# Last layer of an attention, expert and MLP kernel: six groups of three token tiles in place of nine groups of two

## The edit

Groups become three tiles wide (384 tokens) and there are six. A block is 128 hidden features by 384 tokens (128x384 in a bank of its own), 16 blocks a group, 96 in all; up is 12 matmuls of 384 columns, down 9 of 512. The elementwise instructions are the same ones on 384 columns. There are two x2T, for even and odd groups, the odd one in memory that attention's output no longer needs; the rows of the next group are turned a tile at a time in blocks 8, 10 and 12, through one PSUM bank, and split there. Output copies are released bank by bank, stored one at a time in blocks 4, 6 and 8; they lie where raw weights lay. The token numbers are read where they are kept, without a second copy. The first group's first tile is loaded by ScalarE's queue, the other two by SyncE's, ahead of the input weights. The late weight splits come after blocks 3 and 6. All loops of the layer are unrolled. In VectorE's step a wait for its own last result is moved behind `low_gT`; nothing else there changes.

```diff
-    GT = 2
+    GT = 3
     NG = TILES // GT
     GW = GT * P
-    NB = FF // 512 * GT
-    FPB = 512 // GW
+    NB = FFC
+    TURN_AT = (8, 10, 12)
+    STORE_AT = (4, 6, 8)
...
+        x2T_odd = at_once([("x2T_odd", [P, 2, DC, GW], F32R)])[0]
...
-        x2T = sb("x2T", [P, 2, DC, GW], F32R)
-        th = sb("th", [P, 2, 512])
-        gT = sb("gT", [P, 2, 2, 512], F32R)
-        h_sq = sb("h_sq", [P, 2, 512])
-        is_large = x_sb[:, :, :].rearrange("p t d -> p (t d)")[:, CHUNKS * CHUNK:CHUNKS * CHUNK + 2 * 512] \
-            .rearrange("p (b n) -> p b n", b=2)
-        poly = sb("poly", [P, 2, 512])
+        x2T_even = sb("x2T_even", [P, 2, DC, GW], F32R)
+        th = sb("th", [P, 2, GW])
+        sb("h_sb_rest", [P, F - 2 * GW])
+        gT = sb("gT", [P, 2, 2, GW], F32R)
+        sb("hT_rest", [P, 2 * F - 4 * GW])
+        h_sq = sb("h_sq", [P, 2, GW])
+        poly = sb("poly", [P, 2, GW])
+        x_flat = x_sb[:, :, :].rearrange("p t d -> p (t d)")
+        is_large = x_flat[:, CHUNKS * CHUNK:CHUNKS * CHUNK + 2 * GW].rearrange("p (b n) -> p b n", b=2)
+        x2T = (x2T_even, x2T_odd)
+        y2 = x_flat[:, 2 * CHUNK:2 * CHUNK + GT * DM].rearrange("p (t d) -> p t d", t=GT)
...
-            return ps[:, b % 4, :]
-
-        def x2T_bank(half):
-            return ps[:, 4 + half, :]
+            return ps[:, b % 4, 0:GW]
+
+        FIRST_TURNS = (4, 5, 7)
+        TURNS = 4
+
+        def x2_bank(g, j):
+            return ps[:, FIRST_TURNS[j] if g == 0 else TURNS, :]
 
         def out_bank(j):
-            return ps[:, 6 + j, :]
-
-        def x2T_half(part, half):
-            return x2T[:, part, half * 2:half * 2 + 2, :].rearrange("p c n -> p (c n)")
+            return ps[:, 5 + j, :]
+
+        def x2T_of(g, part, j):
+            return x2T[g % 2][:, part, :, j * P:(j + 1) * P]
+
+        def by_chunks(x):
+            return x.rearrange("p (c n) -> p c n", c=DC)
...
-        SPLIT_AFTER = {2: 2, 5: 3}
+        SPLIT_AFTER = {3: 2, 6: 3}
...
+                if e == E - 1 and q == CHUNKS - 1:
+                    sp.wait_ge(xs_trans, PICKED)
+                    sp.wait_ge(y_stored, 16 * stored_for(0))
+                    sp.dma_start(xs2[:, 1:GT, 0:YW], ranked[:, 1:GT, 0:YW]).then_inc(x2_landed, 16)
...
-            def store_out(g):
-                pool.wait_ge(tokens_ready, g + 1)
-                for j in range(GT):
-                    pool.wait_ge(o_ready, GT * g + j + 1)
-                    pool.indirect_dma_start(
-                        out=out[:, :], out_offset=bass.IndirectOffsetOnAxis(ap=token_now[:, j:j + 1], axis=0),
-                        in_=y2[:, j, :], in_offset=None).then_inc(o_stored, 16)
-
-            for b in range(NB):
-                inner_terms(0, b, first=True)
-            for g in range(1, NG):
+            def store_out(t):
+                pool.wait_ge(tokens_kept, t // GT + 1)
+                pool.wait_ge(o_ready, t + 1)
+                pool.indirect_dma_start(
+                    out=out[:, :], out_offset=bass.IndirectOffsetOnAxis(ap=token_u[:, t:t + 1], axis=0),
+                    in_=y2[:, t % GT, :], in_offset=None).then_inc(o_stored, 16)
+
+            for g in range(NG):
                 for b in range(NB):
                     inner_terms(g, b)
-                    if b == STORE_AT:
-                        store_out(g - 1)
-            store_out(NG - 1)
+                    if g and b in STORE_AT:
+                        store_out(GT * (g - 1) + STORE_AT.index(b))
+            for j in range(GT):
+                store_out(GT * (NG - 1) + j)
...
-            def mlp_turn_rows(g):
-                pe.wait_ge(x2_landed, 16 * (g + 1))
-                for half in range(2):
-                    for c in range(2):
-                        for j in range(GT):
-                            mm = pe.transpose(x2T_bank(half)[:, c * GW + j * P:c * GW + (j + 1) * P],
-                                              xs2[:, j, (2 * half + c) * P:(2 * half + c + 1) * P], ident[:, :])
-                    mm.then_inc(x2_trans, 1)
+            def mlp_turn_rows(g, j):
+                pe.wait_ge(x2_landed, x2_landings(g))
+                if g:
+                    pe.wait_ge(x2T_ready, GT * g + j)
+                for c in range(DC):
+                    mm = pe.transpose(x2_bank(g, j)[:, c * P:(c + 1) * P], xs2[:, j, c * P:(c + 1) * P], ident[:, :])
+                mm.then_inc(x2_trans, 1)
 
             def mlp_up(g, b):
-
                 if b == 0:
-                    pe.wait_ge(x2T_ready, 2 * g + 2)
-                for fc in range(FPB):
-                    for c in range(DC):
-                        for pw, px in PASSES:
-                            at = in_ring(E % 2, pw, c * FF + (b * FPB + fc) * P)
-                            mm = pe.matmul(hid(b)[:, fc * GW:(fc + 1) * GW], ring[:, at:at + P], x2T[:, px, c, :],
-                                           start=(c == 0 and px + pw == 0), stop=(c == DC - 1 and pw == 1))
+                    pe.wait_ge(x2T_ready, GT * (g + 1))
+                for c in range(DC):
+                    for pw, px in PASSES:
+                        at = in_ring(E % 2, pw, c * FF + b * P)
+                        mm = pe.matmul(hid(b), ring[:, at:at + P], x2T[g % 2][:, px, c, :],
+                                       start=(c == 0 and px + pw == 0), stop=(c == DC - 1 and pw == 1))
                 mm.then_inc(m_psum, 1)
-            def mlp_down(g, b, first=False):
-                if b == 0 and first:
+            def mlp_down(g, b):
+                if g == 0 and b == 0:
                     pe.wait_ge(y_ready, ITEMS)
-                if b == 0 and not first:
-                    pe.wait_ge(o_ready, GT * g)
-                if b % BPC == 0 and (first or b == NB - BPC):
+                if g == 0 and b % BPC == 0:
                     pe.wait_ge(w_out_ready, b // BPC + 1)
                 pe.wait_ge(gT_ready, NB * g + b + 1)
                 for j in range(GT):
-                    for fc in range(FPB):
-                        for px, pw in PASSES:
-                            at = in_ring((E + 1) % 2, pw, (b * FPB + fc) * DM)
-                            cols = slice(fc * GW + j * P, fc * GW + (j + 1) * P)
-                            mm = pe.matmul(out_bank(j), gT[:, b % 2, px, cols], ring[:, at:at + DM],
-                                           start=(b == 0 and fc == 0 and px + pw == 0),
-                                           stop=(b == NB - 1 and fc == FPB - 1 and px == 1))
-                mm.then_inc(g_used, 1)
-
-            def mlp_group(g, first=False, turn_next=True):
-
+                    if b == 0 and g:
+                        pe.wait_ge(o_ready, GT * (g - 1) + j + 1)
+                    for px, pw in PASSES:
+                        at = in_ring((E + 1) % 2, pw, b * DM)
+                        mm = pe.matmul(out_bank(j), gT[:, b % 2, px, j * P:(j + 1) * P], ring[:, at:at + DM],
+                                       start=(b == 0 and px + pw == 0), stop=(b == NB - 1 and px == 1))
+                    if b == NB - 1:
+                        mm.then_inc(o_psum, 1)
+                if b < NB - 1:
+                    mm.then_inc(g_used, 1)
+
+            def mlp_group(g):
                 for b in range(NB):
-                    if not (first and b < 2):
+                    if not (g == 0 and b < 2):
                         mlp_up(g, b)
-                    if b == NB - 1 and turn_next:
-                        mlp_turn_rows(g + 1)
-                    if not (first and b < LAG):
-                        mlp_down(*block_back(g, b, LAG), first)
+                    if b in TURN_AT and g + 1 < NG:
+                        mlp_turn_rows(g + 1, TURN_AT.index(b))
+                    if not (g == 0 and b < LAG):
+                        mlp_down(*block_back(g, b, LAG))
...
+            def low_x2T(g, j):
+                dve.wait_ge(x2T_high, GT * g + j + 1)
+                low_of(x2T_of(g, 1, j), by_chunks(x2_bank(g, j)), x2T_of(g, 0, j)).then_inc(x2T_ready, 1)
...
-            def mlp_group(g, first=False, turn_next=True, stored=False):
+            def mlp_group(g):
                 for b in range(NB):
-                    if b == 1 and not first:
-                        name_tokens(g - 1, first=not stored)
-                    if b == NB - 1 and turn_next:
-                        low_x2T(g + 1)
-                    subtract_tanh(g, b, None if first and b == 0 else block_back(g, b, 1))
-                    if first and b in SPLIT_AFTER:
+                    subtract_tanh(g, b, None if g == 0 and b == 0 else block_back(g, b, 1))
+                    if g == 0 and b in SPLIT_AFTER:
                         low_w_out(SPLIT_AFTER[b])
-                    if b == NB - 4 and turn_next:
+                    if g + 1 < NG and b == TURN_AT[0] - 1:
                         keep_tokens(g + 1)
+                    if g + 1 < NG and b in TURN_AT:
+                        low_x2T(g + 1, TURN_AT.index(b))
...
```

(68 more changed lines are left out.)

65 lines of the change are left out of this document (28 added, 37 removed).

## What the kernel has to compute

```python
def _moe2_ref(x, w_in, w_out):      # x (2304, 512), w_in (512, 2048), w_out (2048, 512)
    h = x @ w_in
    g = h - np.tanh(h)
    return (g @ w_out).astype(np.float32)
```

## Where the time went without the edit

| what | us |
|---|---|
| median of 3 runs | 1104.46 (1103.8 to 1104.7) |
| the profiled execution | 1104.04 |
| its span, first to last instruction | 1102.2 |
| TensorE busy in the span | 1051.2 (95%) |
| VectorE, GpSimd, ScalarE busy | 669.9, 764.3, 458.9 |

### Its profile

One profiled execution on the slowest core, in us unless ns is written; L12 is line 12 of the kernel. 1 busy time (PEld: TensorE's weight loads), 2 busy tenths in 40 slices (PEclk: granted clock), 3 DMA queues, 4 the chain that ended last, 5 costly groups with the idle time before them and its releaser, 6 DMA issues.

```text
span 1102.2 us, 19688 instructions
## 1 busy us (share of the span) xinstructions
PE 1051.2 (95%) x6484; PEld 878.0 (80%) x6485; DVE 669.9 (61%) x1246; ACT 458.9 (42%) x871; POOL 764.3 (69%) x721
## 2 busy tenths in 40 slices
PE   6999999999984999999999999899999999999997
PEld 5767777677763788888888888799999999999995
DVE  5777777777765132323233226967787777877774
ACT  5777777777752122222222223323333333333332
POOL 5788888666621867967899603867777777777774
PEclk9999999999997899999999999989999999999999
DMA  6453554533491555635555521001000010000000
GB/s 120 126 128 99 155 132 108 141 89 90 121 334 59 198 203 190 194 123 198 190 191 200 177 71 39 20 1 39 13 26 19 19 38 14 24 19 19 19 18 22
DMA packets 100312, 109.82 MB, mean 100 GB/s; under 512 B 64736, under 2 KB 64736, under 8 KB 99744
## 3 DMA queue, kind: packets, MB, share of 16 engines
q1 hardware_dynamic: 84656, 78.89, 24.9%
q10 hardware_dynamic: 12480, 19.99, 5.4%
q0 software_dynamic: 3120, 10.24, 2.5%
HBM read 68.01 MB, written 27.32 MB: 86 GB/s over the span
## 4 chain that ended last, share of the span: by engine, by line
PE 76%; POOL 9%; DVE 6%; issue 5%; ACT 2%; DMA 1%; POOLq 0%; SPq 0%; ACTq 0%; DVEq 0%
PE ps L1075 17%; PE ps L1092 16%; PE ps L1053 12%; PE ps L1031 11%; PE ps L895 5%; PE ps L874 4%; PE ps L860 4%; PE ps L1041 2%; POOL k_low L640 2%; POOL q_dup L628 2%; POOL x_sorted L744 1%; PE ps L881 1%; PE ps L907 1%; POOL thresh L647 1%; PE ps L1020 1%
## 5 line engine op out<-in xcount | busy, mean ns | idle before, releaser
L1075 PEld LDWEIGHTS ps<-x2T,ring 128*128 128x128 f32 x1728 | 218.5, 193 | 11.2 <-DVE x2T L1350 6.1
L1075 PE MATMUL ps<-x2T,ring 128*128 128x256 f32 x1728 | 220.9, 285 | 5.2 <-DVE x2T L1350 5.2
L1092 PE MATMUL ps<-ring,gT 128*128 128x512 f32 x864 | 210.4, 393 | 1.6 <-DVE gT L1350 1.6
L1092 PEld LDWEIGHTS ps<-ring,gT 128*128 128x128 f32 x864 | 157.7, 189 | 32.6 <-issue 1.8
L787 POOL TENSOR_SCALAR x_sb<-h_sq 128x512 f32<-128x512 f32 x72 | 144.7, 2010 | 6.1
L1031 PE MATMUL ps<-ring,xT 128*128 x600 | 143.3, 395 | 0.9 <-DVE xT L1350 0.8
L1053 PE MATMUL ps<-ring,hT 128*128 x600 | 143.0, 394 | 0.8 <-DVE hT L1350 0.8
L784 POOL TENSOR_SCALAR poly<-h_sq 128x512 f32<-128x512 f32 x72 | 49.9, 693 | 132.5 <-ACT h_sq L1666 122.2
L593 POOL TENSOR_TENSOR ring<-x_sb,ring 128x2048 fp32r<-128x2048 f32 x30 | 138.2, 4607 | 2.5
L1161 DVE SCALAR_TENSOR_TENSOR probs<-ps,thresh,probs 128x576 f32<-128x576 f32 x144 | 115.5, 812 | 38.6 <-ACT probs L1513 25.0
L1031 PEld LDWEIGHTS ps<-ring,xT 128*128 128x128 f32 x600 | 111.2, 189 | 23.4 <-issue 1.5
(11 more groups left out here) (176 smaller groups left out, 1493.1 us busy)
## 6 DMA issues: line engine op xcount, KB each, us to landing
x_sb<-in_moe_w_dram SPq DMA_DIRECT2D x26, 1024.0 KB, 6.0
q_dup<-q_dup SPq DMA_DIRECT2D x30, 288.0 KB, 3.7
x_sorted<-y_sb ACTq DMA_DIRECT2D x1, 6425.0 KB, 27.3
y_ranked<-y_sb ACTq DMA_DIRECT2D x25, 256.5 KB, 4.2
xs<-x_sorted ACTq DMA_DIRECT2D x22, 257.0 KB, 2.8
k_hl<-k_low SPq DMA_DIRECT2D x30, 160.0 KB, 2.4
xs<-y_ranked SPq DMA_DIRECT2D x8, 513.0 KB, 3.8
v_in<-in_v_dram SPq DMA_DIRECT2D x32, 128.0 KB, 2.6
```

Of the source, the lines that this page charges most:

```text
L1075: mm = pe.matmul(hid(b)[:, fc * GW:(fc + 1) * GW], ring[:, at:at + P], x2T[:, px, c, :], start=(c == 0 and px + pw == 0), stop=(c == DC - ...
L1092: mm = pe.matmul(out_bank(j), gT[:, b % 2, px, cols], ring[:, at:at + DM], start=(b == 0 and fc == 0 and px + pw == 0), stop=(b == NB - 1 ...
```

## A guess before measuring

The prediction took TensorE's matmuls, start to start, to bound the layer, plus losses at its beginning and end. Its terms, -5.8 - 2.8 + 0.4 = -8.2 us, gave 1096.2 us, range 1091 to 1102.

## Measured

New time over old: 0.9943, so faster.

The changed kernel takes 1098.32 us (median of five runs, 1095.42 to 1099.88) against 1104.46 before: 0.9943 of the time, 95% interval 0.9925 to 0.9961, or 6.1 us less. The same kernel again, on another occasion (e1), took 1099.4 against 1105.02: 0.9947 (0.9934 to 0.9960). The forecast was 1096.2, in a range of 1091 to 1102. The profiled execution took 1097.21 us, its span is 1095.2; that is 6.8 us less than the profiled execution before, where 8.2 were forecast.

The account below looks back on a forecast made before the run.

Parts of the forecast that it names:

- Up and down matmuls: Last layer: 1728 ups of 256 columns become 1152 of 384 at 174.4 ns, -5.8 us; 864 downs unchanged, 0.
- The beginning: Start of the last layer: TensorE loses 6.5 us in place of 9.3 while VectorE is late, -2.8 us.
- Rivals B: Start of the layer: pieces of idle time bring the slow clock once, 1097.5 to 1099 us, chance 0.10.
- E: Start of the layer: the stall stays, or shared bank waits recur in every group; 1099 to 1101 us, chance 0.08.
- Turning: Transposes of the next group's rows: 72 before and after, copies and subtractions unchanged in busy time, 0.
- The end: After the last up: 1.5 us lost waiting for the last block in place of 1.1, +0.4 us.
- Before the layer proper: Work ahead of the layer, where part of the first group's load moves to SyncE's queue: 0.
- Rival A: Up matmuls: 384 columns cost nearly in proportion, 178 to 179.4 ns; 1100.5 to 1102 us, chance 0.10.
- rival C: Every block: VectorE becomes the bound, from a step of 4.24 us; up to 1135 us, chance 0.04.
- the two halves of the change: Last layer: wider blocks, -5.8 us on up matmuls, and rows turned ahead, -2.8 us at the start, simply summed.
- The Trainium skill's 2.5 ns per matmul: Up matmuls: columns / 2.4 GHz plus about 2.5 ns would gain 1.5 us in place of 5.8; the trace row was preferred.
- pieces below 5.18: Start of the layer: the remaining idle pieces, none as long as the earlier 5.18 us wait, were charged no slow clock.

Follow-up runs that it names:

- e5: The changed kernel with tiles turned in blocks 13, 14 and 15 in place of 8, 10 and 12: 1150.6 us, 1.0415 of the kernel before.
- e10: The changed kernel with VectorE's product and last subtraction reading th in SBUF in place of h in PSUM: 1109.1 us, one run.
- e3: The unrolled kernel before, still two tiles and 128x512 blocks, rows turned ahead in block 5 into a second buffer: 1097.76 us, 0.9937 of the kernel before.
- e2: The kernel before with the last layer's loops unrolled on TensorE, VectorE and ScalarE, nothing else: 1104.92 us, 1.0006 of the kernel before.
- after: The changed kernel itself, as first measured: 1098.32 us, 0.9943 of the kernel before.
- e4: The changed kernel with late weight splits after blocks 7 and 10, not 3 and 6, turning in 6, 9 and 12: 1095.36 us, 0.9914 of the kernel before.
- e6: The changed kernel with turning in blocks 6, 9 and 12, weight splits left where they are: 1097.45 us, 0.9936 of the kernel before.
- e8: e3 with turning in block 4, not 5, and weight splits after blocks 4 and 7, not 2 and 5: 1098.9 us, 0.9945 of the kernel before.
- e11: The changed kernel without GpSimd's third instruction, the mask of large values, from the third block on: 1096.1 us, one run.
- e12: e4 with TensorE's order in pairs, up of two blocks, then down of two blocks: 1103.56 us, 0.9990 of the kernel before.

## Afterwards

### Why the prediction was right

Its direction and range were right, and both parts of its mechanism are in the traces: up matmuls that cost less per column, and a start without the long wait. Their weights were not: the larger term came out at half its size, the smaller one at nearly twice. That the sum of -8.2 lies within 1 us of what the stretch shows is luck, since the two errors, +3.1 and -1.9, have opposite signs.

- **Up and down matmuls, -5.8 and 0 forecast.** Measured: 72 x 5.62 = 404.6 before, 96 x 4.187 = 401.9 after (from the gaps of single matmuls), -2.7. The term mis-sized is the price of a block. The 384 column matmul came as estimated (174.4 forecast, 175 measured, 173.3 undisturbed). What I missed is that the earlier trace rows hold two prices in one: the pace of a matmul and what a change of kind adds. The clean paces, 120, 173.3 and 226.7 ns, would have given 7.7 us; 96 times 67 ns in place of 72 times 20 take 5.0 of them. Only 0.5 of these 5.0 is that there are more blocks (24 x 0.02). The rest is that a change costs more in the new order: the ups now pay behind it too, and runs of 9 down matmuls never settle.
- **The beginning, 9.3 lost before, 6.5 forecast after, -2.8.** By the same count TensorE had 9 x 2.10 + 7 x 2.08 + 0.44 = 33.9 us of work between 677.78 and 716.30, 38.5 us: 4.6 lost, -4.7. A step took 3.4 us and not 3.7, a split 3.0 and not 2.6. The 5.18 us wait and the slow clock behind it went, the waits came where they were said to be, the longest before the transposes of block 10, at 1.64 us instead of 2.5. The six instructions of a step are as forecast (3.36 us in sum); what was too high is the allowance for gaps. The instructions overlap instead: the fourth block's step takes 3.29 us from start to start (688.31 to 691.60), and 3.64 where it waits 0.28 for GpSimd. The granted clock was 1.00 throughout the layer, and no group from 1 on has a wait. Rivals B and E are out.
- **Turning, 0.** In steady state: no wait in any group from 1 on. e5 shows that this hangs on place and spacing. The transposes with the slower matmuls behind them come to 0.90 us a group before and 1.30 after: 9 x 0.90 = 8.1, 6 x 1.30 = 7.8, -0.3.
- **The end, +0.4.** From the last up's end (1078.45) to 1087.84 there are 9.4 us with four downs, 8.3: 1.1 lost, as before. 0.
- **Before the layer proper, 0 forecast.** From the start of the last up matmul ahead of them to the next up behind them, the last expert's 24 down matmuls took 5.97 us in place of 5.59, of which 0.06 is that this up is longer: +0.3. TensorE is there earlier (672.05 in place of 672.79) and waits a little, and VectorE ends its last subtraction for them later (671.73 in place of 671.01), the extra turned tile being 0.60 us of it.
- In sum: -2.7 - 0.3 - 4.7 + 0.3 = -7.4; the stretch measures -7.3.

Rival A (384 columns nearly in proportion, 178 ns or more) is out by the 175 ns, rival C (VectorE bound) by its own bound: 3.4 us a step is far from 4.24. e10 shows what C would have looked like.

The forecast took the two halves of the change for additive. They are not: e3 has the turning alone and 7.0 us in the stretch; three tiles in addition (e2 to after, 6.9) bring nothing. They win 2.3 us in steady state (9 x 45.79 = 412.1 against 6 x 68.30 = 409.8) and give it back in group 0: e3 is idle for 2.44 us, the changed kernel for 4.58. I put that down to the lead, since three blocks are 12.5 us and no longer 16.9, but no run varies the lead alone. Once the splits are out of the way, three tiles (e4) are 3.5 us ahead of e3; the two-tile kernel with its splits well placed was not measured.

The Trainium skill's 2.5 ns per matmul ("TensorE: Matmul & The Clock Gate", section "Wait — 56ns, not 53.3ns?") stays in disagreement with the trace: 173.3 ns for 384 columns is 13.3 over 160, and 226.7 for 512 is 13.3 over 213.3. Nor is the pace of one width quite fixed: in e3 the 256 column matmuls that read the second buffer go at 118 ns, the others at 120, and groups take 45.71 and 45.85 us in turn.

### What to carry to other kernels

Take the price of a matmul from where it is undisturbed, and count changes between kinds of matmul as a term of their own. Their price isn't a constant (here 20 ns a block in one order, 67 in the other), so an estimate from the old kernel's rows can be far too low. When a pipeline starts, each deferred piece of work on the late engine should be placed by its due time, neither at the first free place nor behind its user. One more buffer removes a wait only if the work that fills it is placed well: here early and spaced by two blocks or more, while late and close together was worse than no second buffer.

### What the runs showed that I had not expected

**The spread lies ahead of the layer.** The stretch began at 652.3 us in e6 and at 657.4 in e8, though neither edit touches the work before it. Windows where attention ends and the experts begin, columns as in the earlier trace rows: first the kernel before and e6, then two traces of one and the same kernel, the changed one (first here, then e1):

```profile
300.00:330.00 30.00, 25.87 (x181) 19.53 (x181) 20.90 (x52) 18.26 (x35) 9.87 (x24) 0.94 0.85 299
```

```profile
300.00:330.00 30.00, 25.63 (x190) 19.19 (x188) 21.67 (x52) 18.40 (x36) 9.96 (x24) 1.00 0.83 292
```

```profile
330.00:345.00 15.00, 9.66 (x57) 5.27 (x53) 5.18 (x17) 4.58 (x11) 1.44 (x4) 0.89 0.11 41
```

```profile
330.00:345.00 15.00, 11.26 (x58) 5.85 (x57) 4.18 (x11) 4.43 (x11) 1.45 (x4) 0.77 0.13 48
```

e6 gets through 190 matmuls at a granted clock of 1.00 where the kernel before gets through 181 at 0.94. And 57 or 58 matmuls keep TensorE busy for 9.66 us at 0.89 in one trace of the changed kernel, for 11.26 at 0.77 in the other. The clock is a part of the spread; that it is all of it isn't shown, nor what decides between the two courses.

**A wait of 2.25 us was enough for the slow clock** (e8), while 1.52 (e3) and 1.64 (after) were not; the forecast had charged none for pieces below 5.18. But length alone doesn't decide. TensorE's timeline in e10:

```profile
698.63 3.84 PE L1098 MATMUL ps<-ring,gT 128*128 128x512 f32 x9 [2.40 <-DVE gT L1356]
...
721.38 0.63 PE L1074 MATMUL ps<-ident,xs 128*128 128x128 f32 x4 [3.00 <-DVE x2T_odd L1356]
```

Behind the wait of 2.40 us the nine downs take 3.84 us in place of 2.3; behind the longer one of 3.00 the granted clock stays at 1.00 (718 to 728). In e5, waits of 2.08 and 2.15 us were followed by the low level and two of 2.14 were not.

**Two neighbours in SBUF.** With GpSimd's mask left out the weight split takes 2.28 us where it takes 3.08 beside it (e11, timeline), both times it is done:

```profile
691.77 2.28 DVE L1359 TENSOR_TENSOR ring<-x_sb,ring 128x2048 fp32r<-128x2048 f32 x1
```

And in e10 the last subtraction, with both inputs in SBUF, takes 1091 ns on average, twice the 558 that it takes with one input in PSUM; the product, on the same tiles, stays at 546. By forms:

```profile
L1420 DVE TENSOR_TENSOR poly<-th,poly 128x384 f32<-128x384 f32 x68 | 74.2, 1091 | 2.3
...
L1415 DVE TENSOR_TENSOR poly<-th,poly 128x384 f32<-128x384 f32 x67 | 36.6, 546 | 0.0
```

Most of these subtractions take 1.22 us, and they run wholly beside GpSimd's product of two SBUF tiles and its mask; the product on VectorE overlaps only with GpSimd's first instruction, which has one input. That fits the first case, but no run takes GpSimd away from e10.

**TensorE is slower behind a change of shape and tiles**, in this kernel for six matmuls of 384 columns and for all nine of 512, by a fixed pattern that the work taken off the other engines doesn't move. How long it lasts depends on what ran before: downs behind 256 column ups settle at the sixth matmul, those behind 384 column ups at the tenth (e12's shortest run), and 256 column ups behind downs show none of it. What makes it stays open.
